# Gate logits with stationary gates, turned back by a transpose one step later, in a fused attention and two-layer expert kernel

## What was changed

The gates become the stationary operand. `gates_h` holds, for each of two groups of head pairs, 64 columns (4 heads x 16 gates) with zeros where a column belongs to another head; four products with `x_raw` moving accumulate two by two into the two partition halves of `x_bank[:, 0:128]`, at the end of the even step. ScalarE copies the result to `lg_t`, ahead of its copies of k and q, and TensorE turns it back with one transpose into `q_bank` in the odd step. What VectorE does with the logits is unchanged. `x_transposes` waits for ScalarE's copy, since both use `x_bank`. ScalarE's first copy for the expert layers is moved from behind the attention steps to behind the second step of their tail.

```diff
-        gates_h = sb("gates_h", [P, PAIRS, 2, 2 * E])
+        gates_h = sb("gates_h", [P, PAIRS // 2, 2, 4, 2 * E])
+        lg_t = sb("lg_t", [P, P])
...
+            def copy_logits(b, j):
+                act.wait_ge(lt_ps, since(TPB * b + j + 1))
+                act.wait_ge(lg_done, since(TPB * b + j))
+                nc.scalar.activation(lg_t[:, :], x_bank[:, 0:P], ACT.Copy).then_inc(lt_done, 1)
...
+                if half == 0 and exists(b, j - 2, TPB):
+                    copy_logits(b, j - 2)
                 if half == 0 and j + 1 < TPB:
                     copy_k(b, j + 1)
                     copy_q(b, j + 1)
...
-                nc.scalar.activation(gates_h[rows, :, i, :], gates_w[rows, :, :], ACT.Copy,
-                                     scale=-1.0).then_inc(s_gh, 1)
+                for m in range(2):
+                    nc.scalar.activation(gates_h[rows, :, m, 2 * m + i, :], gates_w[rows, m:PAIRS:2, :], ACT.Copy,
+                                         scale=-1.0).then_inc(s_gh, 1)
...
-                attention_steps(act, step, lambda u: load_emb() if u == SUPER else None)
-                first_copy()
+                def after_step(u):
+                    if u == SUPER:
+                        load_emb()
+                    if u == SUPER + 1:
+                        first_copy()
+
+                attention_steps(act, step, after_step)
...
-                dve.wait_ge(lg_done, since(TPB * b + j))
+                dve.wait_ge(lt_ps, since(TPB * b + j))
...
                 pe.wait_ge(x_done, since(TPB * b + j))
+                pe.wait_ge(lt_done, since(TPB * b + j + 1))
                 transposes(x_bank, x_raw[:, :, :].rearrange("p a t -> p (a t)")).then_inc(xt_ps, 1)
+
+            def logits_turned(b, j):
+
+                pe.wait_ge(xr_done, since(TPB * b + j + 1))
+                pe.wait_ge(x_done, since(TPB * b + j))
+                pe.wait_ge(lt_done, since(TPB * b + j))
+                pe.wait_ge(s_gh, 5)
+                for m in range(2):
+                    for g in range(2):
+                        m_ = T.matmul(x_bank[g * D:(g + 1) * D, 0:P], gates_h[:, g, m, :, :].rearrange("p i e -> p (i e)"),
+                                      x_raw[:, 2 * g + m, :], start=(m == 0), stop=(m == 1))
+                m_.then_inc(lt_ps, 1)
 
             def gate_logits(b, j):
 
                 pe.wait_ge(q_done, since(TPB * b + min(j + 4, TPB) if isinstance(b, int) else TPB * b + j + 4))
                 pe.wait_ge(lg_copied, since(TPB * b + j))
-                pe.wait_ge(s_gh, 3)
                 pe.wait_ge(s_pos, since(2 * b + (j - 4) // GROUP + 1))
-                for a in range(PAIRS):
-                    m_ = T.matmul(q_bank[:, a * 4 * E:(a + 1) * 4 * E], x_raw[:, a, :],
-                                  gates_h[:, a, :, :].rearrange("p i e -> p (i e)"), start=True, stop=True)
-                m_.then_inc(lg_done, 1)
+                pe.wait_ge(lt_done, since(TPB * b + j + 1))
+                T.transpose(q_bank[:, 0:P], lg_t[:, :], ident[:, :]).then_inc(lg_done, 1)
...
                         m_.then_inc(pv_done, 1)
+                if half == 0 and exists(b, j - 2, TPB):
+                    logits_turned(b, j - 2)
```

More of the change, by code:

```diff
@@ L233, in attention_moe_moe @@
         lg_done = sem("lg_done")
+        lt_ps = sem("lt_ps")
+        lt_done = sem("lt_done")
         lg_copied = sem("lg_copied")
@@ L244, in attention_moe_moe @@
         CREDIT_BY = {
-            "pe": [q_ps, k_ps, qk_done, p_ps, pv_done, xt_ps, lg_done],
-            "act": [q_done, k_done, exp_done, pt_done[0]],
+            "pe": [q_ps, k_ps, qk_done, p_ps, pv_done, xt_ps, lg_done, lt_ps],
+            "act": [q_done, k_done, exp_done, pt_done[0], lt_done],
             "dve": [scored, pt_done[1], x_done, xr_done, lg_copied, s_pos],
@@ L761, in _ @@
             nc.gpsimd.memset(x_tok[:, :, ID_COL:], 0.0).then_inc(s_const, 1)
-            nc.gpsimd.memset(gates_h[:, :, :, :], 0.0).then_inc(s_gh, 1)
+            nc.gpsimd.memset(gates_h[:, :, :, :, :], 0.0).then_inc(s_gh, 1)
             pool.wait_ge(s_pool0, 2)
```

## The computation

```python
a = np.exp(scores)
a = a / (np.sum(a, axis=-1, keepdims=True) + 1e-09)
x = np.matmul(a, v)                        # 4 x 8 x 768 x 64, then to rows of 512
logits = x @ w_gate                        # 512 x 8
e_idx = np.argmax(logits, axis=1)
gate_w = softmax(logits)[rows, e_idx]
eom = 1.0 / (1.0 + np.exp(-(x @ w_output_gate)))     # 512 x 8
# expert e: out[mask] = gate_w * eom[mask, e] * (relu(x[mask] @ w1[e]) @ w2[e])
```

## Baseline

| | |
|---|---|
| time, median of 3 runs | 1048.29 us (1048.16 to 1048.88) |
| span of the profiled execution | 1048.1 us |
| TensorE busy | 1010.3 us (96%) |
| VectorE busy | 600.9 us (57%) |
| ScalarE busy | 345.2 us (33%) |
| GpSimd busy | 190.0 us (18%) |
| TensorE's share of the chain that ended last | 89% |
| in the stretch 110 to 160 us: TensorE, VectorE, ScalarE, GpSimd | 49.25, 40.70, 35.35, 11.60 of 50 us |

### Its profile

One profiled execution on the slowest core, in us unless ns is written; L12 is line 12 of the kernel. 1 busy time (PEld: TensorE's weight loads), 2 busy tenths in 40 slices (PEclk: granted clock), 3 DMA queues, 4 the chain that ended last, 5 costly groups with the idle time before them and its releaser, 6 DMA issues.

```text
span 1048.1 us, 24622 instructions
## 1 busy us (share of the span) xinstructions
PE 1010.3 (96%) x6898; PEld 724.4 (69%) x6898; DVE 600.9 (57%) x2649; ACT 345.2 (33%) x1125; POOL 190.0 (18%) x390
## 2 busy tenths in 40 slices
PE   3999999999999999999999999999999999999994
PEld 3888888886766757675767676766757666676772
DVE  5788888875585777577657567524343334333232
ACT  3766666744232232223222222112221213212111
POOL 1022222222121222122222112201110101111011
PEclk9999999999999999999999999999999999999998
DMA  9965656855224615151515151355524235111110
GB/s 173 226 161 144 150 143 153 339 178 196 58 64 166 205 42 190 42 194 52 182 41 195 42 193 42 102 175 205 192 92 151 98 139 193 58 33 35 41 39 15
DMA packets 123517, 134.63 MB, mean 128 GB/s; under 512 B 82220, under 2 KB 82220, under 8 KB 123312
## 3 DMA queue, kind: packets, MB, share of 16 engines
q1 hardware_dynamic: 93408, 54.42, 20.2%
q10 hardware_dynamic: 22368, 57.75, 15.8%
q0 software_dynamic: 7664, 21.56, 5.8%
HBM read 105.55 MB, written 26.92 MB: 126 GB/s over the span
## 4 chain that ended last, share of the span: by engine, by line
PE 89%; DVE 6%; issue 2%; DMA 1%; POOL 0%; ACT 0%; DVEq 0%; SPq 0%; POOLq 0%; ACTq 0%
PE bank L1537 29%; PE bank L1547 27%; PE bank L1434 10%; PE bank L1673 5%; PE bank L1649 5%; PE bank L1476 5%; PE bank L1515 4%; PE bank L1450 2%; DVE k_t L1370 1%; DVE q_t L1370 1%; PE bank L1657 1%; DVE neg_s L1370 1%; PE bank L1596 1%; DMA kv<-in_k_dram 1%; PE bank L1595 1%
## 5 line engine op out<-in xcount | busy, mean ns | idle before, releaser
L1537 PEld LDWEIGHTS bank<-x_gt,w_sb 128*128 128x128 f32 x1856 | 210.3, 192 | 8.1 <-issue 8.1
L1537 PE MATMUL bank<-x_gt,w_sb 128*128 128x128 f32 x1856 | 214.4, 276 | 0.0
L1547 PE MATMUL bank<-w_sb,h_t 128*128 128x512 f32 x464 | 204.4, 592 | 0.7 <-issue 0.7
L781 POOL TENSOR_TENSOR pad_p<-zeros 128x1 f32<-128x1 f32 x159 | 39.5, 249 | 785.1 <-DVE y_two L1344 235.5
L1547 PEld LDWEIGHTS bank<-w_sb,h_t 128*128 128x128 f32 x464 | 85.7, 190 | 97.1 <-issue 97.1
L997 ACT ACTIVATE h_t<-bank 128x256 f32<-128x256 f32 x168 | 62.3, 384 | 267.6 <-PE bank L1537 248.8
L1537 PEld LDWEIGHTS bank<-x_gt,kv 128*128 128x128 f32 x832 | 94.3, 192 | 4.1 <-issue 4.0
L1537 PE MATMUL bank<-x_gt,kv 128*128 128x128 f32 x832 | 95.8, 276 | 0.0
L1547 PE MATMUL bank<-kv,h_t 128*128 128x512 f32 x208 | 91.7, 593 | 0.0
L1339 DVE CAST sidx<-r 128x1 int32<-128x1 f32 x31 | 4.8, 154 | 144.8 <-PE bank L1547 117.3
L1370 DVE CUSTOM_DVE_ANT_0 k_t<-y_two,nbias 128x512 f32<-128x512 f32 x128 | 80.8, 687 | 0.0
(11 more groups left out here) (205 smaller groups left out, 1437.1 us busy)
## 6 DMA issues: line engine op xcount, KB each, us to landing
w_sb<-in_moe_w_dram ACTq DMA_DIRECT2D x18, 2048.0 KB, 8.0
kv<-in_moe_w_dram ACTq DMA_DIRECT2D x8, 2048.0 KB
x_g<-bins SPq DMA_DIRECT2D x120, 133.0 KB
w_sb<-in_moe_w_dram SPq DMA_DIRECT2D x4, 2048.0 KB, 7.6
q_in<-in_q_dram SPq DMA_DIRECT2D x24, 256.0 KB, 3.9
kv<-in_k_dram SPq DMA_DIRECT2D x24, 256.0 KB, 4.4
kv<-in_v_dram SPq DMA_DIRECT2D x24, 256.0 KB, 3.5
kv<-in_moe_w_dram SPq DMA_DIRECT2D x2, 2048.0 KB
```

Source lines behind the costliest of these rows:

```text
L781: return nc.gpsimd.tensor_tensor(pad_p[:, at:at + 1], zeros[:, 0:1], zeros[:, 0:1], ALU.add)
L1537: m_ = T.matmul(banks[k][:, f * P:(f + 1) * P], w1[:, c * FF + at:c * FF + at + P], x_gt[:, c, :], start=(c == 0), stop=(c == KC - 1))
L1547: m_ = T.matmul(banks[4][:, :], h_t[:, c, :], w2[:, c * DM:(c + 1) * DM], start=(c == 0), stop=(c == FC - 1))
```

## A guess before measuring

The prediction took TensorE to bound the attention stage: 1048.3 - 4.3 (TensorE time saved) + 2.0 (kept by the VectorE and GpSimd chain) = 1046.0 us, between 1041.8 and 1050.0 us.

## Measured

Run time went down by 0.73%.

The changed kernel takes 1040.99 us (median of 4 runs, 1040.5 to 1041.09), against 1048.59 us (1048.16 to 1049.86) for the kernel before beside it: a ratio of 0.9927 with a 95% interval of 0.9915 to 0.9939, 7.6 us faster. The forecast was 1046.0 us, 1041.8 to 1050.0.

A forecast was written before the change was run, and what follows sets the result against it.

The forecast's parts named there:

- the give-back: In every third tile of attention, the VectorE and GpSimd chain was to keep about half the gain, +2.0 us.
- TensorE bounds the attention stage and what comes off it comes off the end: Attention's chain of waits is almost wholly TensorE, so 0.18 us saved per tile over 24 tiles gives 4.3 us.
- The new form costs 0.51 + 0.12 us per tile, so 0.18 us are saved, 4.3 us in all: Gate logits on TensorE: eight products 0.51 us plus one transpose 0.12 us replace 0.81 us, in 24 tiles.
- The chain over VectorE and GpSimd takes back about half of the gain, 2 us: Every third tile: VectorE waits 2.50 us for GpSimd's window copy, leaving next to no slack; +2.0 us.
- The place of the products: Products now stand before the odd step's scores: VectorE gets them 0.51 us later, while the odd step is shorter behind them.
- The strongest other side, about 1056 us: Later k copy slides window copy, scores, reduction by 0.5 us; TensorE waits 0.3 to 0.35 us per tile; slower had 0.22.

## Looking back

### Why the forecast had the direction and missed the size

**What made the kernel faster.** The gate products take less TensorE time in a stage in which TensorE is nearly always busy. With the gates stationary, in two halves of 64 columns, a tile's eight product records and the transpose back take 0.44 + 0.11 us of the chain of waits, where the old form, `x_raw` stationary with 128 columns, took 0.81 us. Over attention's steady part, the 20 of 24 tiles in which the chain of waits stays on TensorE, that is 4.8 us of the 7.2 us by which that part is shorter in the trace. The other 2.8 us (0.3 us go the other way elsewhere) are time lost at the ranks, two small products in every third tile that count each row's place within its expert, from input that VectorE prepares. In five of six groups TensorE stood idle for 0.31 to 0.36 us ahead of them, and the first of them then took 0.37 us of the chain. Now 0.44 us of products stand ahead of the scores. That delays TensorE against VectorE, and it also delays GpSimd's copy of the window of k, which had run beside VectorE's last three additions and stretched them (0.80 to 0.92 us in these five groups, 0.57 after). The input is there 0.24 to 0.52 us before TensorE needs it, the gaps are gone (with 0.1 us of new ones elsewhere, 1.5 us), and the first ranks take 0.14 to 0.24 us (1.3 us). How the gain splits between the later TensorE and the later copy isn't shown by a run of its own. With the copy alone held back in the kernel before, the gap went, the ranks stayed at 0.37 us, and the time fell by 0.9 us (1047.36 us).

**The two parts were tested apart.** With the old products moved to the new place the kernel took 1050.94 us, 2.7 us more than before: the waits at the ranks were gone, but the old products cost 1.01 us per tile there. The new form in the same place took 1040.99 us, 9.95 us less. With two useless transposes per tile added to the changed kernel, so that TensorE's work was nearly what it was before (0.77 against 0.81 us per tile), it took 1045.29 us, 2.9 us less than before: 0.8 us of that are the missing 0.04 us in 20 tiles, and about 2.1 us are the waits.

**Step by step.** The forecast was 5.0 us above the measured time. Of these, 2.8 us are the time at the ranks, which it put at nothing; 2.0 us are the give-back, which didn't come; 0.5 us are the products, less the 0.3 us that went the other way. A range moved down by either of the first two would have held the time.

- *TensorE bounds the attention stage and what comes off it comes off the end.* Right for its steady part, 20 of the 24 tiles. Adding 0.22 us of transposes to each tile cost 4.3 us, and 20 tiles give 4.4; the trace after has 7.2 us less in that part, and 7.6 us were measured.
- *The new form costs 0.51 + 0.12 us per tile, so 0.18 us are saved, 4.3 us in all.* Too dear. The 0.51 us were half of a step's value products, which have the same shape; the products took 0.44 and the transpose 0.11 us, so that 0.26 us are saved per tile. The count erred the other way, since only 20 tiles lie in the part that TensorE bounds: the saving there is 16.2 - 9.24 - 2.20 = 4.8 us. That 4.3 was so near is two errors that partly cancel. Why these products are cheaper per record than the value products (55 against 64 ns) isn't shown.
- *The chain over VectorE and GpSimd takes back about half of the gain, 2 us.* Wrong, the first of two steps that failed. It rested on one execution in which VectorE, in every third tile, waited 2.1 to 2.8 us, until GpSimd's window copy was over. Even there TensorE's gaps ahead of the q transposes came to 0.3 us in all. In a second trace of the same kernel this wait is 1.0 to 1.2 us, which is only the time until the scores are there, and in the changed kernel VectorE also starts 1.30 us after the score products begin. TensorE's q transposes were held up by 0.06 us in two tiles (0.07 us in the tile that the prediction read): nothing was given back.
- *The place of the products.* The second step that failed, and the larger. The prediction saw only a price in it (scores 0.5 us later) and put a gain at nothing without a reason. It was a gain of 2.8 us in the trace: the trace before showed 0.36 us of idle time ahead of the ranks in one tile of three, and work moved ahead of it fills it. That row was in the same chain from which the other prices were read, and wasn't used.
- *The strongest other side, about 1056 us: k, window copy, scores and reduction slide, and TensorE waits.* It didn't come. ScalarE's copy of the logits takes 0.25 to 0.28 us and the k copy begins up to 0.65 us after the score products, instead of 0.43, in the tiles with a scatter; GpSimd is busy with the scatter for longer than that, and between 60 and 200 us TensorE has no gap but the two of 0.06 us.
- *Not priced: the tail.* Behind the steady part, through the last tiles and into the expert layers, nothing was gained (26.8 us before, 26.9 after). The chain there runs mostly over VectorE, and the new copy on ScalarE stands open once, 0.29 + 0.14 us.

**Why the new form is cheaper.** A product in f32 stands as two records. The old form moved 32 columns and the new one moves 128, and still a record took 101 ns of the chain before (0.81 / 8) and 55 ns after (0.44 / 8): the moving columns weren't what it cost. The weight loads filled 23.3 us before and 11.3 after, for 192 loads: 121 ns for one of 128 columns, 59 ns for one of 64. The Trainium skill, "TensorE: Matmul & The Clock Gate", section "LDWEIGHTS (loading the stationary operand)", says that the load time goes by the columns and gives columns / 1.2 in ns, an estimate of 107 and 53 ns. The trace agrees that half the columns take half the time, with both figures 11 to 13% higher. Whether the alternation between the two halves of the output matters was tried too: with both products of a half in a row the eight records took 0.49 instead of 0.44 us and the kernel about 1 us more (1042.01 us), a small part. A kernel with 64-column loads that don't end in two halves of the output wasn't run, so the load width is the cause by the load times, not by a run of its own.

### What to carry to other kernels

On a TensorE-bound stage, price a product with few moving columns by the load of its stationary operand; if the other operand is a constant with fewer columns, swap them and turn the result back, as long as load plus transpose stay below the old load. Look for idle gaps of the bounding engine, and put work that has to be done anyway right ahead of them: the place was worth 2 to 3 us here, but only for work that is cheap in that place; the old products lost more there than the gaps gave. And before a wait of another engine is made a term of the sum, check that it holds the bounding engine, and if possible that it is there in a second execution.

### What the runs showed of the hardware that was not expected

- VectorE's wait of about 1.2 us beyond its operands, up to the end of a GpSimd copy in every scatter tile of one execution, was absent from a second trace of the same kernel; the span differed by 1.5 us (1048.1 and 1046.6 us). Where it comes from wasn't settled.
- The same eight product records took 0.81 us of the chain behind transposes and 1.01 us between the value products and the score products. What stands beside a product is the likely cause; but the output also went to another bank (`x_bank` instead of `q_bank`), and the two weren't tried apart.
- Three additions of 128x8 on VectorE took 0.91 us while GpSimd copied 128x384 in SBUF, and 0.57 us when the copy was held until later. Beside a GpSimd copy of 128x128 alone they took 0.57 us too (changed kernel). The Trainium skill, "GPSIMD Engine Reference", section "1. Specifications", tells of shared SBUF interfaces and contention with VectorE instructions that have two SBUF inputs; these have two, and the trace agrees, 0.34 us for three.
